# Four sums of weight blocks, made by GpSimd between two sums of values

## The diff under test

The four sums of w2's blocks leave VectorE's list, where they stood between the third softmax maximum and the second transposition of batch 0. They enter GpSimd's list between its second and its third sum of values of batch 0. The sums of w1's blocks stay where they were, and so does GpSimd's wait for them. The counts of `w_added` are the same.

```diff
--- before.py
+++ after.py
@@ -667,11 +667,28 @@
                     pool.wait_ge(g_out[1], 32 * at)
                 pool.tensor_tensor(gst[:, 1:4, :], kb[:, 1:4, 0, :], kb[:, 1:4, 1, :], ALU.mult).then_inc(g_ready, 1)
 
+            def w2_sums():
+
+                a11, a12, s2, s3, s1, a22, s4 = (wr[:, 1, n, :, :] for n in range(BLOCKS))
+                for n in (0, 2):
+                    pool.wait_ge(w12_in[1][n], 16)
+                pool.tensor_tensor(s3, a11, s1, ALU.subtract).then_inc(w_added, 1)
+                pool.wait_ge(w12_in[1][3], 16)
+                pool.wait_ge(w_added, 5)
+                pool.tensor_tensor(s1, s1, a22, ALU.add).then_inc(w_added, 1)
+                pool.wait_ge(w_added, 6)
+                pool.tensor_tensor(s2, s1, a11, ALU.subtract).then_inc(w_added, 1)
+                pool.wait_ge(w12_in[1][1], 16)
+                pool.wait_ge(w_added, 7)
+                pool.tensor_tensor(s4, a12, s2, ALU.subtract).then_inc(w_added, 1)
+
             for m in range(2):
                 pool_k(0, m)
             pool.wait_ge(w_added, 4)
-            for m in range(3):
+            for m in range(2):
                 pool_v(0, m)
+            w2_sums()
+            pool_v(0, 2)
             for m in range(2):
                 pool_k(1, m)
             pool_v(1, 0)
@@ -1434,19 +1451,19 @@
         def _(dve):
             own = Tally(0)
 
-            def w_sums(m):
-
-                a11, a12, s2, s3, s1, a22, s4 = (wr[:, m, n, :, :] for n in range(BLOCKS))
+            def w_sums():
+
+                a11, a12, s2, s3, s1, a22, s4 = (wr[:, 0, n, :, :] for n in range(BLOCKS))
                 for n in (0, 2):
-                    dve.wait_ge(w12_in[m][n], 16)
+                    dve.wait_ge(w12_in[0][n], 16)
                 dve.tensor_tensor(s3, a11, s1, ALU.subtract).then_inc(w_added, 1)
-                dve.wait_ge(w12_in[m][3], 16)
-                dve.wait_ge(w_added, 4 * m + 1)
+                dve.wait_ge(w12_in[0][3], 16)
+                dve.wait_ge(w_added, 1)
                 dve.tensor_tensor(s1, s1, a22, ALU.add).then_inc(w_added, 1)
-                dve.wait_ge(w_added, 4 * m + 2)
+                dve.wait_ge(w_added, 2)
                 dve.tensor_tensor(s2, s1, a11, ALU.subtract).then_inc(w_added, 1)
-                dve.wait_ge(w12_in[m][1], 16)
-                dve.wait_ge(w_added, 4 * m + 3)
+                dve.wait_ge(w12_in[0][1], 16)
+                dve.wait_ge(w_added, 3)
                 dve.tensor_tensor(s4, a12, s2, ALU.subtract).then_inc(w_added, 1)
 
             def lo_w(m, n):
@@ -1653,7 +1670,7 @@
             dve.tensor_scalar(mod0[:, :], mod1[:, :], -1.0, 1.0, ALU.mult, ALU.add).then_inc(dve_done, 1)
             dve.wait_ge(dve_done, own.next())
             soft_max(0, 0)
-            w_sums(0)
+            w_sums()
             soft_sum(0, 0)
             soft_max(0, 1)
             soft_turn(0, 0)
@@ -1661,7 +1678,6 @@
             soft_sum(0, 1)
             lo_w(0, 1)
             soft_max(0, 2)
-            w_sums(1)
             soft_turn(0, 1)
             soft_sum(0, 2)
             soft_max(0, 3)
```

## What the kernel has to compute

```python
# 8 batches, 8 heads, 576 tokens, head width 64; N = 4608 rows
k_p = k.reshape(B, H, Sp, pool, D).mean(axis=3)        # pool = 8, Sp = 72
v_p = v.reshape(B, H, Sp, pool, D).mean(axis=3)
scores = scale * np.matmul(q, k_p.transpose(0, 1, 3, 2))
scores = scores - np.max(scores, axis=-1, keepdims=True)
attn = np.exp(scores)
attn = attn / (np.sum(attn, axis=-1, keepdims=True) + 1e-09)
x = np.matmul(attn, v_p)                                # laid out as 4608 x 512
a = x @ w1                                              # w1, w2: 512 x 1024
b = x @ w2
x = (a * b @ w3) @ w_out                                # w3: 1024 x 1024, w_out: 1024 x 512
logits = x @ w_gate + modality_bias[modality_id]
e_idx = np.argmax(logits, axis=1)                       # one expert per row
h = np.maximum(x[mask] @ e_w1[e], 0.0)                  # for each expert e
out[mask] = gate_w[mask, None] * (h @ e_w2[e])
```

## The kernel as it stood

| | us |
|---|---|
| median of three runs | 1157.42 |
| span of the profiled execution | 1294.5 |
| TensorE matmul busy in that span | 1192.0 |
| VectorE busy | 674.9 |
| ScalarE busy | 399.4 |
| GpSimd busy | 555.3 |
| VectorE busy, 40 to 50 us | 9.03 of 10.00 |
| VectorE busy, 60 to 70 us | 9.86 of 10.00 |
| TensorE busy, 70 to 80 us | 6.88 of 10.00 |
| GpSimd busy, 70 to 80 us | 4.52 of 10.00 |

### One profiled run, no edit

One profiled execution on the slowest core, in us unless ns is written; L12 is line 12 of the kernel. 1 busy time (PEld: TensorE's weight loads), 2 busy tenths in 40 slices (PEclk: granted clock), 3 DMA queues, 4 the chain that ended last, 5 costly groups with the idle time before them and its releaser, 6 DMA issues.

```text
span 1294.5 us, 29767 instructions
## 1 busy us (share of the span) xinstructions
PE 1192.0 (92%) x11982; PEld 1098.4 (85%) x11983; DVE 674.9 (52%) x1260; ACT 399.4 (31%) x906; POOL 555.3 (43%) x565
## 2 busy tenths in 40 slices
PE   9989999999999999999999978897888898878887
PEld 7879999999999999999999966677777787767776
DVE  1998988988987665344545822223222432233222
ACT  1666555556555333332323301111111311111111
POOL 2446767766774555000001064443333354433333
PEclk9999999999999999999999987889889898898898
DMA  9836536437443343443446224110111011110011
GB/s 351 298 102 183 150 111 197 131 116 208 111 139 94 103 115 114 135 143 127 134 136 225 66 74 163 41 35 32 32 34 39 24 42 39 35 32 32 32 41 41
DMA packets 103779, 137.88 MB, mean 107 GB/s; under 512 B 20083, under 2 KB 70003, under 8 KB 103668
## 3 DMA queue, kind: packets, MB, share of 16 engines
q1 hardware_dynamic: 41060, 79.51, 19.4%
q10 hardware_dynamic: 53040, 36.29, 9.6%
q0 software_dynamic: 9568, 20.51, 4.9%
HBM read 93.58 MB, written 43.21 MB: 106 GB/s over the span
## 4 chain that ended last, share of the span: by engine, by line
PE 46%; another core or an unknown queue 10%; issue 3%; DVE 1%; ACT 1%; POOL 0%; DMA 0%; ACTq 0%; POOLq 0%; DVEq 0%
PE rt L787 6%; PE rt L788 6%; PE rt L789 6%; PE x2p L787 5%; PE ab L789 5%; PE x2p L789 5%; PE x2p L788 5%; PE ab L788 5%; PE ab L787 5%; DVE htl L1980 1%; ACT hth L1406 1%; PE ab L943 0%; DMA out<-y_out,tok_c 0%; DVE gl L1545 0%
## 5 line engine op out<-in xcount | busy, mean ns | idle before, releaser
L1980 DVE SCALAR_TENSOR_TENSOR htl<-ab,hth 128x512 fp32r<-128x512 f32 x76 | 52.3, 691 | 292.2 <-ACT hth L1406 222.7
L788 PE MATMUL ab<-xtl,e1h 128*128 128x256 f32 x608 | 171.6, 282 | 4.3 <-issue 4.3
L789 PE MATMUL ab<-xth,e1l 128*128 128x256 f32 x608 | 170.2, 280 | 4.2 <-issue 4.2
L787 PE MATMUL ab<-xth,e1h 128*128 128x256 f32 x608 | 170.5, 280 | 3.0 <-issue 2.8
L1406 ACT ACTIVATE hth<-ab 128x512 fp32r<-128x512 f32 x76 | 45.3, 598 | 414.3 <-PE ab L789 229.8
L752 POOL DMA_INDIRECT xq<-x_rows,idx_q x152 | 145.1, 955 | 55.9 <-issue 42.9
L763 POOL DMA_INDIRECT out<-y_out,tok_c x38 | 38.5, 1014 | 243.6 <-DVE y_out L2001 240.0
L787 PE MATMUL x2p<-e2h,hth 128*128 128x512 f32 x152 | 70.7, 465 | 64.1 <-DVE htl L1980 59.2
L787 PEld LDWEIGHTS ab<-xth,e1h 128*128 128x128 f32 x608 | 114.8, 189 | 5.6 <-issue 4.9
L788 PEld LDWEIGHTS ab<-xtl,e1h 128*128 128x128 f32 x608 | 115.1, 189 | 5.2 <-issue 4.5
L789 PEld LDWEIGHTS ab<-xth,e1l 128*128 128x128 f32 x608 | 115.0, 189 | 3.3 <-issue 3.3
(11 more groups left out here) (236 smaller groups left out, 3528.3 us busy)
## 6 DMA issues: line engine op xcount, KB each, us to landing
gr<-g_rows SPq DMA_DIRECT2D x36, 512.0 KB, 3.5
kv<-in_v SPq DMA_DIRECT2D x24, 512.0 KB, 4.7
qt<-in_q ACTq DMA_DIRECT2D x38, 256.0 KB, 4.3
kv<-in_k SPq DMA_DIRECT2D x16, 576.0 KB, 5.3
g_rows<-gst ACTq DMA_DIRECT2D x72, 128.0 KB, 2.8
g_rows<-gst ACTq DMA_DIRECT2D x36, 256.0 KB, 3.2
x_rows<-xr SPq DMA_DIRECT2D x36, 256.0 KB, 2.2
stage<-in_moe_w SPq DMA_DIRECT2D x8, 1024.0 KB
```

The costliest lines, as they stand in the source:

```text
L787: pe.matmul(outp, lh, rh, start=first, stop=False)
L788: pe.matmul(outp, lh, rl, start=False, stop=False)
L789: return pe.matmul(outp, ll, rh, start=False, stop=last)
L1980: dve.scalar_tensor_tensor(out=htl[:, fs, :].rearrange("p f n -> p (f n)"), in0=ab[n // 2][:, n % 2, :], scalar=0.0, in1=hth[:, fs, :].rea ...
```

## On the chip

Run time stayed within half a per cent, up by 0.28%.

| kernel | runs | median us | lowest to highest |
|---|---|---|---|
| before, same chip | 6 | 1158.10 | 1156.09 to 1160.85 |
| after | 6 | 1161.82 | 1159.65 to 1162.96 |

The ratio of the times is 1.0028, with a 95% interval of 1.0016 to 1.0040: the change costs about 3 us.

A forecast was written before the change was run, and what follows sets the result against it. Close to bound by VectorE from 46 to 73 us; GpSimd's lateness moves weighted values to about 76 us, 3.1 us of slack absorbs half, 2.5 to 3 us remains, about 0.5 us returns: 1159.7 us, range 1156.0 to 1164.0.

The forecast's parts named there:

- The relief of VectorE: Batch 0's weighted values: about 6.0 us of sums leave VectorE's list, TensorE's 3.12 us wait could vanish, gaining up to 3.1 us.
- The price of the sums: Before GpSimd's third sum of values: four take 10.3 us, 11 to 13 beside VectorE; late by 5 to 7 us.
- The rest of the sum: Behind batch 1's score at about 73 us: 0.88 us score, 2.02 us half piece, weighted values at about 76 us.
- The rival: Contention: GpSimd's sums beside VectorE's work cost the time wherever they stand, 2 to 4 us above the kernel before.

## Review

### Why the prediction was right

The change made the kernel slower by about 3 us: 1161.82 us against 1158.10, ratio 1.0028 (1.0016 to 1.0040), and 1.0037 (1.0024 to 1.0050) when timed again. The prediction was 1159.7 us against 1157.42, slower by 2.3 us.

**Main cause.** Four sums of w2's blocks stand in front of GpSimd's third sum of values. That sum's store frees the buffer for the keys of batch 1, and TensorE needs the summed keys for the first score of batch 1. The sums took 10.3 us, and GpSimd had 5.9 us free there, 1.2 us of which passed before the blocks of w2 had arrived. The third sum of values ended 5.5 us later (58.98 against 53.51 us), and the score began 4.6 us later (71.82 against 67.24 us; in a second pair of profiles 3.5 us later). With the same sums spread over GpSimd's list, so that none delays values or keys, the ratio to the kernel before was 1.0003 (0.9994 to 1.0013). The change, timed beside it on the same chip, had 1.0037 (1.0024 to 1.0050). With two of the sums ahead of the third sum of values and two behind it the ratio was 1.0010, with three ahead and one behind 1.0017, with all four behind 1.0025: the order of the score's start (68.8, 70.6 and 71.9 us), though neighbouring intervals overlap. The place is shown as the cause. The size is followed only in part: in two pairs of profiles the first block product begins 1.5 to 1.6 us later, the profiled executions of the change end 1.6 and 2.8 us after that of the kernel before (1157.9 and 1159.1 us against 1156.3), and the medians differ by 3 to 4 us.

**The relief of VectorE** was put at up to 3.1 us, the wait of TensorE for VectorE. With the sums left out altogether the kernel took 0.9971 of the time before (0.9958 to 0.9984), 3.1 us less. That kernel also has GpSimd's list free, and with the four sums spread out over GpSimd's list the median did not fall. So the relief was sized well as an upper bound, and in the change TensorE got none of it: the wait for VectorE turned into a wait of 5.8 us for the keys.

**The price of the sums** was put at 10.3 us alone and 11 to 13 us beside VectorE. They took 10.3 us, started 1.2 us later than I had them (their data landed only then), and the third sum of values ended at 59.0 us for a predicted 59.5. The 11 to 13 us beside VectorE did not come. The score was forecast for 73 us and came at 71.8.

**The rest of the sum** came out near in part by luck. I added 0.9 us for the score and 2.0 us for half a piece of the product of w3 and w_out behind it, and got 76 us for the weighted values. They began at 76.5 us. The score came 1.2 us earlier than I had it, and the two took 1.9 us more (1.25 and 3.54 us), because the clock had fallen while TensorE waited (0.69 in the stretch from 70 to 80 us). The prediction had no such term, and the two errors nearly cancel. In a second profile of the change the low clock added 1.3 us. Filling the wait with 92 dummy matmuls, whose results nobody reads, brought the half piece back to 2.0 us and the time not at all (1.0045, 1.0031 to 1.0060). In that run's profile the clock was at 0.83 from 90 to 100 us instead. How much the lower clock adds in a usual run stays open, and it may be much: over all executions on one chip the mean granted clock was 0.9985 in the kernel before and 0.9958 in the change. By my estimate that is 0.0027 of 1158 us, or 3.1 us of full clock, an upper bound, as part of it falls into the wait, where it costs nothing. The predicted ratio, 1.0020, lies within the interval of the first timing and just below that of the second.

**The rival**, that GpSimd and VectorE hold each other up, is real as a mechanism and is not what set this time. With VectorE's four sums left in place and four idle ones on GpSimd, the last three of VectorE's sums took 2.7 to 2.8 us each instead of 1.22 us alone, and the kernel's ratio to the one before was 1.0037 (1.0023 to 1.0051), with a 5.5 us wait of TensorE for VectorE. The Trainium skill's page "SBUF — State Buffer", section "SBUF: two separate sides", says that a VectorE instruction with two SBUF inputs and a GpSimd instruction that reads SBUF take a shared port in turn, each held for its whole length. The traces agree in part. In the change, a low part of VectorE that began 0.06 us behind a sum of GpSimd ended 1.1 us after it did and took 3.38 us instead of 1.21. Beside the idle sums, though, one sum of each engine took 2.83 us together, under the 3.58 us of the two alone (1.22 and 2.36). In the change itself the contention cost TensorE nothing that the trace shows: ahead of the late score VectorE still stood idle for 3.9 us, and behind it five low parts of w2 took 8.0 us instead of 6.2, while TensorE had earlier work to do.

**What the contention also bears on** is how much an early start is worth. With the sums spread out, the first block product began at 80.5 us instead of 84.7, and the median did not fall. The five low parts of w2 took 9.2 us beside GpSimd, TensorE was busy for 6.8 of the next 10 us, and 1.6 us of the start was left at its next score; why the median shows not even that stays open. With GpSimd's two sums of values of batch 1 held back as well, the five took 5.8 us, and the ratio was 0.9988 (0.9973 to 1.0003): probably a gain, not one that the interval secures. A wait of 2.8 us for VectorE's softmax subtraction was left there.

### What to carry to other kernels

Work taken from a full engine lands in another engine's list, and its price is the lateness of whatever stands behind it there: follow that to the loads which it lets go, and place the work in waits of that list where nothing follows that is needed early. A wait of 5.9 us holds 5.9 us of work at the rate that holds under contention, not at the rate of a lone instruction: sums put at 2.4 us took up to 3.4. A start that comes 4 us earlier is worth 4 us only if the engine behind the next few waits is early too. And where a forecast sum comes out right, compare its terms with the trace as well: here an early score and a low clock cancelled.

### What the runs showed of the hardware

- A 128x1024 sum of two SBUF operands took GpSimd 2.36 us at best and up to 3.4 us where VectorE worked beside it. VectorE took 1.22 us alone and 2.7 to 2.8 us beside GpSimd's idle sums, one of each engine in 2.83 us.
- An idle wait of 5.8 us left TensorE at half clock for the work behind it: 3.54 us for a half piece that takes 2.02. In the one profile with the wait filled, the clock fell 20 us later instead. The Trainium skill's page "TensorE: Matmul & The Clock Gate", section "HAM oscillation — how this bites in real kernels", describes idle gaps that lower the clock again in mid-kernel, and the trace agrees: the granted clock was 0.50 from 70 us on, 4 us into the wait. That filling a gap pays is not borne out here (1.0045 filled, 1.0037 not).
